# State increments in three groups of 32 columns, and at another place in the order of work

## The chip, the cores and the metric

One core of a Trainium2 chip. The metric is the device time of one execution in microseconds. Before the change it is 877.85 us, the median of three runs (878.96, 877.85, 876.50).

## The reference

Three stages, all in fp32. The first is a linear attention with a complex decay per position and channel, over 4 batches, 8 heads, 768 positions and a head width of 48. For each batch and head a complex 48 x 48 state is carried along the positions:

```
a = (a_re, a_im) * min(|a|, 0.999) / (|a| + 1e-6)
S(t) = a(t) * S(t-1) + outer(k(t), v(t))        # rows of S are scaled by a, complex
y(t) = q(t) @ real(S(t))
```

The heads' outputs stand beside one another, 384 wide, for 3072 tokens. The second stage is `elu(x @ w_in) @ w_out` with an inner width of 2048, the third `max(x @ w1, x @ w2, x @ w3) @ w_out` with an inner width of 768.

## The kernel before

**Attention.** The positions are cut into six chunks of 128. Each chunk has four batches, called rows, and two rows make a unit: 12 units, 24 rows. `n` counts rows and `u` units; the two rows of a unit are `a` (first) and `b` (second). Within a chunk the decay is split into magnitude and angle (scans, logarithm, arctangent, sines on ScalarE, VectorE and GpSimd), `q` and `k` are scaled and turned by it and go through DRAM to come back as columns `qt` and `kt`, 96 partitions (48 real, 48 imaginary) for each head. For one row TensorE then does four blocks:

- scores (`scores`, 32 matmuls): `kt` by `qt`, in column groups of 32, into two PSUM banks `s0` and `s1`. VectorE copies them through a mask into `sc` (`masked`).
- `k` back in rows (`k_rows`, eight transposes) into two banks; ScalarE copies them into `kr`, 128 positions x 8 heads x 96 (`kr_evac`).
- outputs (`outputs`, 32 matmuls, 16 in the first chunk): `sc` by the values `vv`, and the state `st` by `qt`, in column groups of 32, into a bank `y`. ScalarE and VectorE split it into a high part `xh` and a low part `xl`.
- the increment of the state (`increment`): for each of 8 heads one matmul with `kr` of that head, 128 x 96, as the stationary operand and 64 or 48 columns of `vv` as the moving one, into a bank `inc`. VectorE adds it to the state (`state_add`). The rows of the last chunk need none, so 20 of the 24 rows have one.

An fp32 matmul leaves two records in the trace, each with a weight load: an increment 16, the scores 64, the outputs 64 or 32. All of them come from one helper, so their line is L1750; transposes are L1765.

**First MLP.** It runs on TensorE between these blocks. `first(g)` makes 128 inner columns for one tile of tokens (9 matmuls of 512 columns, or 18 of 256 while the first two half tiles run), ScalarE and VectorE make the elu (`ge`, `gh`), GpSimd the low part `gl`, and `second(g)`, two steps later, multiplies by `w_out`. Each product is three fp32r matmuls with high and low parts.

**Order of work.** It is written out by hand. Each kind of attention work has an offset in the table `AT` (units 0 and 1 have tables of their own, `AT_FIRST` and `AT_SECOND`); work `what` of unit `u` stands at position `x = 16 u + AT[what]`. Every engine walks through the positions in order. On TensorE the positions are spread over the halves between `first(g)` and `second(g-2)`: in the first half tiles about one and a half a half, later one a half. At one position TensorE does, in this order, transposes, scores, outputs, increment of whatever is due there. On VectorE the position's work comes behind the elu of its step: masks first, then `x_low`, then `state_add`, then the rest.

**PSUM ring.** The attention blocks share three banks (5 to 7) in a ring. The order of turns is taken from the table too: `filling` waits until the block three turns earlier in the same bank has been copied out. An increment also waits until both `kr` copies of its row are done, and for `vv`. The load of `vv` for the next unit waits on SyncE's queue until outputs and increments of this unit are made.

**Second MLP.** It follows from about 600 us on, and TensorE is nearly always busy there.

Of the kernel before, what the change touches and what calls it, by code (L numbers as in the profile page):

```python
# [19 lines left out]
def build(nc, q, k, v, a_re, a_im, w_in, w_out, w1, w2, w3, w_fin, out):  # L20
# [9 lines left out]
    D2 = 2 * D  # L30
# [20 lines left out]
    QUAD = 32  # L51
# [9 lines left out]
        "scan_phi": -8, "reduced": -6, "decayed_a": -8, "decayed_b": -8, "sines": -4, "rotate_q_a": -4, "rotate_k_a": -2,  # L61
        "rotate_q_b": 1, "rotate_k_b": 4, "state_decay": 2, "s_a": 6, "s_b": 10, "kr_a": 7, "kr_b": 11, "masked_a": 5,
        "masked_b": 10, "kr_evac_a": 7, "kr_evac_b": 11, "state_decayed_a": 6, "state_decayed_b": 6, "y_a": 7, "y_b": 11,
        "inc_a": 9, "inc_b": 15, "state_add_a": 9, "state_add_b": 15, "x_high_a": 8, "x_low_a": 8, "x_high_b": 12,
        "x_low_b": 12, "load_a": -22, "load_q": -7, "load_k": -7, "load_v": 7, "store_q_a": -3, "load_qt_a": -1,
        "store_k_a": -2, "load_kt_a": 2, "store_q_b": 2, "load_qt_b": 8, "store_k_b": 8, "load_kt_b": 9, "store_ends": -6,
        "load_ends": -4, "tile": 13, "negative": -13, "small": -15,
# [68 lines left out]
    with ctx:  # L136
        def sb(name, shape, dt=f32, c=ctx):
            return c.enter_context(nc.sbuf_tensor(name, shape, dt))
# [73 lines left out]
        kr = sb("kr", [P, H, D2], f32, s1)  # L212
# [192 lines left out]
        def keeps(n):  # L405
            return n < (NU - UPC) * PAIR
# [16 lines left out]
        def filling(pe, what, n):  # L423
            z = place[what, n]
            if z >= RING:
                pe.wait_ge(free[z % RING], z // RING)
            return bank[ATT + z % RING], full[z % RING]
# [6 lines left out]
        def emptied(eng, what, n):  # L434
            z = place[what, n]
            eng.wait_ge(free[z % RING], z // RING + 1)
# [7 lines left out]
        def unit_of(n):  # L444
            return n // PAIR
# [1302 lines left out]
        def _(pe):  # L1748
            def mm(dst, lhsT, rhs, start, stop, onto=False):
                return nc.tensor.matmul(dst, lhsT, rhs, start=start, stop=stop, skip_group_check=onto)  # L1750
# [30 lines left out]
            def increment(n):  # L1781
                e = n % 2
                if not keeps(n):
                    return
                emptied(pe, "kr0", n)
                emptied(pe, "kr1", n)
                pe.wait_ge(l_v, 16 * (unit_of(n) + 1))
                dst, done = filling(pe, "inc", n)
                for h in range(H):
                    cols = slice(h // 2 * DP, h // 2 * DP + DS) if h % 2 == 0 else slice(h // 2 * DP + DS, h // 2 * DP + DP)  # L1790
                    last = mm(dst[0:D2, cols], kr[:, h, :], values(e)[:, cols], True, True)
                last.then_inc(done, 1)

            def values(e, turned=False):
                return vv[:, e, int(turned)].rearrange("p j d -> p (j d)")
# [65 lines left out]
            def attention(x):  # L1861
                def now(what):
                    return at(x, what) is not None

                if now("kr_a"):
                    k_rows(PAIR * at(x, "kr_a"))
                if now("kr_b"):
                    k_rows(PAIR * at(x, "kr_b") + 1)
                if now("s_a"):
                    scores(PAIR * at(x, "s_a"))  # L1870
                if now("s_b"):
                    scores(PAIR * at(x, "s_b") + 1)
                if now("y_a"):
                    outputs(PAIR * at(x, "y_a"))
                if now("y_b"):
                    outputs(PAIR * at(x, "y_b") + 1)
                if now("inc_a"):
                    increment(PAIR * at(x, "inc_a"))
                if now("inc_b"):
                    increment(PAIR * at(x, "inc_b") + 1)  # L1880
# [118 lines left out]
```

## Time and profile before

| | |
|---|---|
| median of three runs | 877.85 us |
| the profiled execution's own time | 876.35 us |
| its span | 874.6 us |
| TensorE busy | 801.5 us, 92% |
| VectorE, ScalarE, GpSimd busy | 599.7, 573.9, 356.1 us |
| chain that ended last | TensorE 79%, ScalarE 9%, VectorE 6%, issue 4% |

The span runs from the first instruction to the last; 1.75 us of the execution lie around it. A busy TensorE is not TensorE at its peak: the records of matmuls overlap, so the step from one start to the next is read, not the duration. "Idle before" at the end of a row is what the engine waited, and for whom. The chain of waits goes from the last instruction back to what released it.

### The profile page before, as it was taken

What the parts mean: (1) busy time and instruction counts of PE and PEld (TensorE: products, weight loads), DVE (VectorE), ACT (ScalarE), POOL (GpSimd) and SP (SyncE); (2) the same over time, 40 slices, a digit from 0 to 9 for tenths busy, and PEclk for the clock granted to TensorE, in tenths of its full rate; (3) what the DMA queues carried; (4) which work ended last, traced back from release to release, by engine and by line L of the source; (5) the groups of instructions that cost most, each with busy time, mean ns of one, the idle gap of its engine ahead of it and who ended that gap; (6) DMA issues with size and microseconds to landing.
All of it is one profiled execution on the core that took longest, in us unless ns stands there. A gap on an engine that the chain in (4) does not pass through costs nothing.

```text
span 874.6 us, 18258 instructions
## 1 busy us (share of the span) xinstructions
PE 801.5 (92%) x6952; PEld 720.3 (82%) x6952; DVE 599.7 (69%) x985; ACT 573.9 (66%) x982; POOL 356.1 (41%) x315
## 2 busy tenths in 40 slices
PE   0177989999999999999999999998899999999998
PEld 0166979888888888888888888887799999999998
DVE  6678886857575757575757433998877777777771
ACT  7778877787878777877777634666645545545541
POOL 3055543534444443434343522333861441451450
PEclk9997999999999999999999999999999999999999
DMA  8675162727262726272625534014002002101001
GB/s 330 152 211 188 56 206 69 228 76 224 74 188 74 224 74 188 75 223 74 188 74 190 142 100 145 1 55 144 1 1 83 28 1 76 34 1 55 1 1 55
DMA packets 77319, 94.20 MB, mean 108 GB/s; under 512 B 15920, under 2 KB 60592, under 8 KB 77104
## 3 DMA queue, kind: packets, MB, share of 16 engines
q1 hardware_dynamic: 77232, 93.04, 34.6%
q8 instruction: 55, 0.90, 0.5%
q14 instruction: 32, 0.26, 0.1%
HBM read 64.63 MB, written 28.39 MB: 106 GB/s over the span
## 4 chain that ended last, share of the span: by engine, by line
PE 79%; ACT 9%; DVE 6%; issue 4%; DMA 1%; POOL 1%; SPq 0%; DVEq 0%; ACTq 0%; POOLq 0%
PE bank L1750 78%; ACT t L919 4%; PE bank L1765 1%; ACT ge L919 1%; DVE t L1221 1%; DVE t L1218 1%; DMA ai<-in_a_im 1%; DVE sc L1356 1%; ACT gh L919 1%; DVE tm L1221 1%; ACT tm L919 1%; DVE st L1221 0%; DVE qp L1221 0%; DVE ge L1218 0%; ACT sn L919 0%
## 5 line engine op out<-in xcount | busy, mean ns | idle before, releaser
L808 POOL TENSOR_TENSOR gl<-ge,gh 128x512 fp32r<-128x512 f32 x96 | 134.6, 1405 | 250.4 <-ACT gh L919 249.8
L1750 PE MATMUL bank<-xh,wih 128*128 128x512 f32 (+1 forms) x336 | 125.4, 373 | 2.2 <-DVE xl L1221 1.3
L1750 PE MATMUL bank<-gh,woh 128*128 128x512 f32 (+1 forms) x336 | 124.8, 371 | 2.6 <-POOL gl L808 2.6
L1218 DVE SCALAR_TENSOR_TENSOR ge<-ge,bank 128x512 f32<-128x512 f32 x96 | 65.8, 685 | 87.3 <-ACT ge L919 86.2
L1750 PE MATMUL bank<-xl,wih 128*128 128x512 f32 (+1 forms) x336 | 122.5, 365 | 0.0
L1750 PE MATMUL bank<-xh,wil 128*128 128x512 f32 (+1 forms) x336 | 122.4, 364 | 0.0
L1750 PE MATMUL bank<-gl,woh 128*128 128x512 f32 (+1 forms) x336 | 120.8, 360 | 0.0
L1750 PE MATMUL bank<-gh,wol 128*128 128x512 f32 (+1 forms) x336 | 120.7, 359 | 0.0
L919 ACT ACTIVATE ge<-bank 128x512 f32<-128x512 f32 x96 | 56.8, 592 | 79.3 <-PE bank L1750 76.1
L919 ACT ACTIVATE t<-t 128x768 f32<-128x768 f32 (+1 forms) x117 | 91.7, 790 | 10.5 <-DVE t L1221 3.2
L919 ACT ACTIVATE tm<-bank 128x384 f32<-128x384 f32 x120 | 55.4, 493 | 62.6 <-DVE had L1221 31.3
L805 POOL TENSOR_TENSOR tm<-tg,tm 128x384 f32<-128x384 f32 x48 | 51.6, 1078 | 105.0 <-ACT tm L919 96.7
L1221 DVE TENSOR_TENSOR tm<-tm,bank 128x384 f32<-128x384 f32 x96 | 52.9, 551 | 52.9 <-PE bank L1750 29.5
L1750 PE MATMUL bank<-yh,z03h 128*128 128x384 f32 x240 | 81.8, 341 | 7.4 <-DVE tm L1221 4.8
L919 ACT ACTIVATE gh<-ge 128x512 fp32r<-128x512 f32 x96 | 60.1, 626 | 42.2 <-DVE ge L1218 27.1
L1750 PE MATMUL bank<-yh,z03l 128*128 128x384 f32 x240 | 80.5, 335 | 0.0
L1750 PE MATMUL bank<-yl,z03h 128*128 128x384 f32 x240 | 80.4, 335 | 0.0
L1750 PEld LDWEIGHTS bank<-gh,woh 128*128 128x128 f32 x336 | 63.4, 189 | 16.3 <-issue 4.3
L1750 PEld LDWEIGHTS bank<-xh,wih 128*128 128x128 f32 x336 | 65.4, 194 | 13.0 <-issue 1.9
L1750 PE MATMUL bank<-qt,kt 96*32 96x32 f32 (+3 forms) x1536 | 35.6, 251 | 44.0 <-DMA kt<-k_cols 36.6
L1750 PEld LDWEIGHTS bank<-qt,kt 96*32 96x32 f32 x1536 | 32.9, 119 | 50.8 <-issue 50.2
L1750 PEld LDWEIGHTS bank<-xh,wil 128*128 128x128 f32 x336 | 65.3, 194 | 9.6
(124 smaller groups left out, 1969.0 us busy)
## 6 DMA issues: line engine op xcount, KB each, us to landing
vv<-in_v SPq DMA_DIRECT2D x12, 896.0 KB, 7.3
q_cols<-qp SPq DMA_DIRECT2D x24, 384.0 KB, 2.9
k_cols<-kp SPq DMA_DIRECT2D x24, 384.0 KB, 3.9
qt<-q_cols SPq DMA_DIRECT2D x24, 384.0 KB, 4.4
kt<-k_cols SPq DMA_DIRECT2D x24, 384.0 KB, 3.9
qd<-in_q SPq DMA_DIRECT2D x12, 384.0 KB, 5.7
kd<-in_k SPq DMA_DIRECT2D x12, 384.0 KB, 6.7
x_cols<-x2s SPq DMA_DIRECT2D x6, 768.0 KB, 5.1
```

The source lines that it names most:

```text
L805: return nc.gpsimd.tensor_tensor(dst, a, b, op)
L808: return nc.gpsimd.tensor_tensor(dst, whole, high.bitcast(f32), ALU.subtract)
L919: return nc.scalar.activation(dst, src, f, **kw)
L1218: return nc.vector.scalar_tensor_tensor(out=dst, in0=a, scalar=s, in1=b, op0=op0, op1=op1)
L1221: return nc.vector.tensor_tensor(dst, a, b, op)
L1356: nc.vector.copy_predicated(sc[:, HB * z:HB * z + HB, :], mask[:, :, :].bitcast(i32), src[:, :].rearrange("p (h t) -> p h t", t=P)).then_i ...
L1750: return nc.tensor.matmul(dst, lhsT, rhs, start=start, stop=stop, skip_group_check=onto)
L1765: last = nc.tensor.transpose(dst[:, h * D2:(h + 1) * D2], kt[:, n % 2, HB * z + h, :], ident[0:D2, 0:D2])
```

## The change

Two edits. Each head's one matmul with 96 stationary columns becomes three matmuls of 32, each into its own 32 partitions of the same bank and with the same moving columns. And in the table `AT` the increment of the first row goes from offset 9 to 10, where the second row's scores stand (and stand ahead of it at the same position); that of the second row from 15 to 11, behind the second row's outputs. `state_add` goes along, to 10 and 13. The tables of units 0 and 1 stay. The ring's order of turns follows: the first increment's turn now comes behind both score banks of the second row.

```diff
-        "inc_a": 9, "inc_b": 15, "state_add_a": 9, "state_add_b": 15, "x_high_a": 8, "x_low_a": 8, "x_high_b": 12,
+        "inc_a": 10, "inc_b": 11, "state_add_a": 10, "state_add_b": 13, "x_high_a": 8, "x_low_a": 8, "x_high_b": 12,
...
-                    last = mm(dst[0:D2, cols], kr[:, h, :], values(e)[:, cols], True, True)
+                    for i in range(D2 // QUAD):
+                        rows = slice(QUAD * i, QUAD * (i + 1))
+                        last = mm(dst[rows, cols], kr[:, h, rows], values(e)[:, cols], True, True)
```

`D2` is 96 and `QUAD` 32.

## Rows read from the trace of the kernel before

**Rows 1.** The page, TensorE's busy tenths in 40 slices of the span.
```profile
PE   0177989999999999999999999998899999999998
```

**Rows 2.** Waits of TensorE from 62 to 182 us: total, times, longest.
```profile
PE bank L1750 <- DVE xl L1221: 1.3, 1, 1.3
```

**Rows 3.** Busy time by engine in a stretch of 44 us, then clock and DMA.
```profile
300.00:344.00 44.00, 44.00 (x450) 36.82 (x448) 27.75 (x45) 33.62 (x50) 18.66 (x17) 1.00 0.44 130
```

**Rows 4.** Timeline of TensorE around a first row's increment: start, duration, what.
```profile
301.58 0.39 PE L1750 MATMUL bank<-xh,wil 128*128 128x512 f32 x1
301.81 1.48 PE L1750 MATMUL bank<-vv,kr 128*96 128x64 f32 x16
303.11 0.48 PE L1750 MATMUL bank<-gh,woh 128*128 128x512 f32 x1
303.43 0.40 PE L1750 MATMUL bank<-gl,woh 128*128 128x512 f32 x1
303.67 0.40 PE L1750 MATMUL bank<-gh,wol 128*128 128x512 f32 x1
```

**Rows 5.** Timeline of TensorE, a second row's outputs, first and last group.
```profile
309.54 0.43 PE L1750 MATMUL bank<-sc,vv 128*32 128x128 f32 x8
...
311.11 0.40 PE L1750 MATMUL bank<-qt,st 96*32 96x128 f32 x8
311.44 0.50 PE L1750 MATMUL bank<-gh,woh 128*128 128x512 f32 x1
```

**Rows 6.** Timeline of TensorE, a second row's scores and what follows.
```profile
305.36 1.32 PE L1750 MATMUL bank<-qt,kt 96*32 96x128 f32 x64
306.61 0.50 PE L1750 MATMUL bank<-xh,wih 128*128 128x512 f32 x1
306.94 0.39 PE L1750 MATMUL bank<-xl,wih 128*128 128x512 f32 x1
```

**Rows 7.** Timeline of ScalarE, copies of the second row's transposes.
```profile
310.15 0.85 ACT L919 ACTIVATE kr<-bank 128x384 f32<-128x384 f32 x2
```

**Rows 8.** Chain of waits in unit 1: start, us, what.
```profile
79.20 0.09 issue
79.29 13.15 PE bank L1750 x152
```

**Rows 9.** Timeline of VectorE: state addition of one row, masks of the next.
```profile
303.90 0.61 DVE L1221 TENSOR_TENSOR st<-bank,st 96x448 f32<-96x448 f32 x1
306.21 1.38 DVE L1356 COPY_PREDICATED sc<-mask,bank 128x512 f32<-128x512 int32 x2 [1.69 <-PE bank L1750]
```

**Rows 10.** Timeline of TensorE, increment of unit 3's second row.
```profile
187.41 1.48 PE L1750 MATMUL bank<-vv,kr 128*96 128x64 f32 x16
```

**Rows 11.** Timeline of TensorE, end of unit 3's outputs.
```profile
179.32 0.43 PE L1750 MATMUL bank<-qt,st 96*32 96x128 f32 x8
181.01 0.50 PE L1750 MATMUL bank<-xh,wih 128*128 128x512 f32 x1 [1.26 <-DVE xl L1221]
```

**Rows 12.** Chain of waits in unit 2.
```profile
124.69 10.14 PE bank L1750 x147
...
136.48 4.33 PE bank L1750 x82
```

**Rows 13.** Timeline of VectorE in unit 2, the elu ahead of the masks.
```profile
133.29 0.66 DVE L1218 SCALAR_TENSOR_TENSOR ge<-ge,bank 128x512 f32<-128x512 f32 x1
```

**Rows 14.** Chain of waits in unit 0.
```profile
48.56 4.61 PE bank L1750 x48
...
53.20 0.63 DVE st L1366
```

**Rows 15.** Timeline of VectorE, two of its splits of weights.
```profile
53.96 2.75 DVE L1221 TENSOR_TENSOR wil<-wir,wih 128x1536 fp32r<-128x1536 f32 x1
...
70.06 1.75 DVE L1221 TENSOR_TENSOR wil<-wir,wih 128x1536 fp32r<-128x1536 f32 x1
```

**Rows 16.** Timeline of GpSimd beside the first of them.
```profile
51.65 3.44 POOL L808 TENSOR_TENSOR wol<-wor,woh 128x1536 fp32r<-128x1536 f32 x1
```

## The prediction

> **What bounds the kernel now.** Read first the row of slices: TensorE is busy nine tenths or more in nearly every slice behind the sixth [rows 1]. Then its waits. From 62 to 182 us it waits for DMA, VectorE, ScalarE and GpSimd in turn; the 1.3 us for `xl` is the last of these [rows 2]. From 182 to 595 us the same view names no wait at all, and in a 44 us stretch (one unit, two rows) TensorE is busy all 44.00 us, ScalarE 33.6 and VectorE 27.8 [rows 3]. So there are two regimes: behind 182 us a microsecond taken from TensorE's stream is a microsecond of the end, so long as the others follow; ahead of it only what lies on the chain of waits counts. Of the 20 increments (ten units keep their state) seven start before 182 us and 13 behind.
>
> **What one increment costs where it stands.** It is alone between two full-array streams: last matmul ahead at 301.58, increment at 301.81, next stream at 303.11 [rows 4]. The normal step of that stream is 0.23, so the block takes 1.30 us, 81 ns for each of 16 records (an fp32 matmul leaves two). The stream behind starts slowly: 0.32 and 0.24 for its first two steps in place of 0.23 and 0.23, 0.10 to 0.11 lost. Together **1.41 us**.
>
> **What it costs in three groups.** 24 matmuls, 48 records, each with 32 stationary columns and 64 or 48 moving ones, 56 in the mean. No such row exists; the nearest are the outputs and the scores, which use 32-column groups too. The outputs do eight records of 128 columns, two for each of four groups, in 0.224 us (309.54 to 311.11 is seven such steps) [rows 5]: 0.112 us for one record of all groups. The new block is 16 such rounds of three groups. In proportion to columns that is 16 x 0.112 x 56/128 = 0.78 us, the lower bound. The scores do 16 rounds with 80 columns in the mean in 1.25 us, the way out to the next stream included [rows 6], 0.078 a round. The line through both gives 0.061 at 56 columns, 0.98 us, the upper bound. The way out is counted twice in that: behind the outputs 0.33 pass in place of 0.22, so 0.11 is not streaming; without it the scores take 0.071 a round and the line gives 0.051, 0.81 us. I take **0.80 us**.
>
> The second edit puts each block where the array is already in 32-column groups: the first row's behind the second row's scores, the second row's behind its outputs. The outputs alternate blocks of 128 and of 96 stationary rows with no loss between [rows 5], so I count nothing for entering, and the slow start behind the block is one that the scores and outputs have already (0.33 in [rows 6] is the second step behind the scores). A steady increment gains 1.41 - 0.80 = **0.61 us** (0.43 to 0.63 by the bounds).
>
> The Trainium skill (TensorE: Matmul & The Clock Gate, section LDWEIGHTS) has the load cost as columns over 1.2 GHz: three loads of 32 cost what one of 96 costs, so the block would not get shorter. By that rule the 48 loads alone take, as an estimate from the page, 1.28 us, and a steady increment would gain near 0.1. The trace disagrees: the scores' 64 loads with their matmuls take 1.25 us [rows 6], 20 ns each, where the rule has 27.
>
> **New waits.** *ScalarE's copies.* The second row's increment used to come four positions later; now it needs both `kr` copies straight behind the outputs. ScalarE ends them at 310.15 + 0.85 = 311.00 [rows 7], and 0.09 passes from such a copy to TensorE (79.20 to 79.29 [rows 8]); the outputs leave TensorE free at about 311.33. The cover is 0.24 us, thin. In proportion the later units look alike. If ScalarE is later, TensorE stands for the difference with the second products queued behind it; I count nothing (bounds 0 and 0.3 a unit). *Bank ring.* The second row's outputs now need the bank of the first increment, freed by VectorE's state addition, which moves behind the two masks. They end at 306.21 + 1.38 = 307.59, and 0.61 more makes 308.2 [rows 9]; the outputs start at 309.54, and later still with 0.80 in front: covered. The transposes now need the masks that the outputs needed anyway, with 2.1 us of first-layer products between. *SyncE's queue.* The load of `v` waits for an earlier increment; its place in the queue is unchanged, and it starts no sooner than the stores ahead of it allow. GpSimd's list does not change.
>
> **The sum, stage by stage.**
> - Units 4 to 9, 12 increments, none waiting: 12 x 0.61 = 7.3 us (5.2 to 7.6). The others follow: a unit shortens by 1.2 us, and ScalarE has 10 us free in it.
> - Unit 3, second row: now at 187.41 [rows 10], behind all waits. It moves into a hole: the outputs' last group starts at 179.32 and TensorE then stands 1.26 us for `xl`, until 181.01 [rows 11]. 0.80 fits. What it waits for, the copies of x, does not hang on the increment, so 181.01 stays and the whole 1.4 us is gained (0.9 if the block overruns).
> - Unit 3, first row: nothing. The chain from 161 to 179 runs through VectorE, whose work is only reordered.
> - Unit 2 lies on the chain in two pieces [rows 12]. The first increment sits in the 10.14 us of TensorE, 124.69 to 134.83, that the masks wait for, but VectorE itself is free only at 133.29 + 0.66 = 133.95 [rows 13]. The masks start 0.9 earlier, end at 135.3; then the state addition (0.61 [rows 9]) stands before the outputs by the ring, so they start about 136.1 in place of 136.48. Behind them, at the end of the 4.33 us that follow on TensorE, 0.80 of the second increment is now in front of the first-layer products that ScalarE waits for at 140.8. Net a **loss** of 0.4 us (0 to 0.8). From there ScalarE carries the chain to 159 us, so the 1.41 us freed at its old place only lengthens TensorE's wait for `kt`.
> - Unit 1, first row: heads the 13.15 us of TensorE from 79.29 to the transposes [rows 8]; gains 0.5 (0 to 0.6). Second row: not on the chain, 0.
> - Unit 0, first row: VectorE copies the state at 53.20 as soon as TensorE is through [rows 14], and its records go at half the pace there (the outputs' 32 and its 16 take the 4.6 us ahead of it). About 1.1 could go. But the next VectorE operation, `wil` at 53.96, takes 2.75 where a free one takes 1.75; GpSimd's `wol` runs from 51.65 to 55.09, and 55.09 + 1.6 is when `wil` ends [rows 14 to 16]. Starting earlier it would, I think, only be held longer, so 0 (0 to 1.1). Second row: 0.
>
> Sum: 7.3 + 1.4 - 0.4 + 0.5 = **8.8 us**. The profiled execution took 876.35 (span 874.6, 1.75 around it), 1.5 below the median of 877.85; its own time would become 867.5. On the median's footing I predict **869.0 us**. The bounds give 5.2 + 0.9 - 0.8 = 5.3 to 7.6 + 1.4 + 0.6 + 1.1 = 10.7, that is 867.1 to 872.6; the wait for `kr` at its upper bound would take 1.8 more in six units, and the spread of a median (876.5 to 878.96) adds about 1 us either way.
>
> **Rivals.**
> - *Weight loads go one after another*, at a pace of columns alone: 81 ns for 96 columns [rows 4] is 27 for 32, the block stays 1.30, a steady increment gains 0.1. 12 x 0.1 + 1.4 in the hole, less about 0.9 in unit 2, is 1.8: 876 us. Against: the scores' 64 loads in 1.25 us [rows 6], 20 ns each. Chance 0.06. The page named above would have it so.
> - *The three groups run one behind the other, slower than before*: all three have the same 128 rows, and should their matmuls not overlap, a block is 48 x 0.112 x 56/128 = 2.35 us, 0.94 more than the 1.41. It decides from 29 ns a record on. Units 4 to 9: +11.3; unit 2 about +2.8; unit 1 +0.9; unit 3 overruns the hole, -0.6: 892 us. Against: the outputs' four groups, equal rows, 28 ns a record at more than twice the columns. Chance 0.04.
> - *TensorE gets free and another engine or a transfer fills the time* in the steady units, as ahead of 182 us: only the hole and unit 1 remain, 876 us. For: ScalarE's thin 0.24. Against: 10 us free in 44. Chance 0.05.
> - *More of the early increments count*: unit 0, unit 1's second row and no loss in unit 2: 3 us more, 866. For: they are on or beside the chain. Against: the holds named above. Chance 0.10.
>
> **The numbers.** Forecast 0.75, with its own range 866.5 to 872.5. A measurement here tells 0.3%, 2.6 us. Faster: forecast, the fourth rival and a little of the others, 0.87; same 0.09; slower 0.04. The range of 865.5 to 873.5 leaves out the first three rivals and a tail.
>
> **What would show it.** 48 records an increment, blocks of 0.8 us behind scores and outputs, from 0.78 to 0.98; no full-array stream broken elsewhere; TensorE without waits from 182 on, above all none for ScalarE's `kr`; its wait for `xl` near 181 us kept and an increment inside it; a longer wait for `kt` near 159. A block of 1.3 us or more, or waits between 182 and 460, would prove the forecast wrong.

## The result, and the profile after

| | before | after |
|---|---|---|
| median of the runs | 877.85 us | 872.41 us (869.98 to 872.64) |
| ratio to the kernel before, 95% interval | | 0.9941 (0.9923 to 0.9958) |
| the profiled execution's own time | 876.35 us | 871.99 us |
| its span | 874.6 us | 870.3 us |
| TensorE busy, records | 801.5 us, 6952 | 791.2 us, 7592 |

The kernel is faster by 0.6%, inside the range given (its upper end is 872.5), but 3.4 us above the forecast of 869.0. The two profiled executions differ by 4.36 us where the sum had 8.8. So the question is where 4.4 us went.

First the new blocks. The timeline of TensorE after the change, a first row's increment behind the second row's scores (unit 9); it answers to [rows 4, 6]. Columns: start, duration, what.

```profile
432.05 1.32 PE L1750 MATMUL bank<-qt,kt 96*32 96x128 f32 x64
433.19 0.97 PE L1750 MATMUL bank<-vv,kr 128*32 128x64 f32 x48
434.09 0.50 PE L1750 MATMUL bank<-xh,wih 128*128 128x512 f32 x1
434.43 0.40 PE L1750 MATMUL bank<-xl,wih 128*128 128x512 f32 x1
```

From the scores to the next stream 2.03 us pass (2.034 by the trace's unrounded starts), where the scores alone took 1.25 [rows 6]: the block costs 0.78. The next view is the second row's increment behind its outputs, the same kernel and engine; it answers to [rows 5].

```profile
307.70 0.42 PE L1750 MATMUL bank<-sc,vv 128*32 128x128 f32 x8
...
309.26 0.40 PE L1750 MATMUL bank<-qt,st 96*32 96x128 f32 x8
309.48 0.97 PE L1750 MATMUL bank<-vv,kr 128*32 128x64 f32 x48
310.38 0.50 PE L1750 MATMUL bank<-gh,woh 128*128 128x512 f32 x1
```

The next stream starts 1.12 behind the last group of the outputs where it was 0.33, so the block costs 0.79. Of the 12 blocks of units 4 to 9, eight cost 0.78 to 0.79 and three 0.83, 0.87 and 0.91. The last, at 222.68, costs 0.85 and, ahead of its outputs, 0.26 of a wait for a bank of the ring. All 12 together take 10.0 us where 12 x 1.41 = 16.9 stood before: 6.9 saved.

The hole at the end of unit 3, again TensorE's timeline; it answers to [rows 11].

```profile
179.28 0.40 PE L1750 MATMUL bank<-qt,st 96*32 96x128 f32 x8
179.50 0.96 PE L1750 MATMUL bank<-vv,kr 128*32 128x64 f32 x48
181.01 0.50 PE L1750 MATMUL bank<-xh,wih 128*128 128x512 f32 x1 [0.55 <-DVE xl L1221]
```

The increment lies in the stall, what is left of the wait for `xl` is 0.55, and the products start at 181.01 in both traces.

Now what is new. TensorE's waits from 182 to 585 us in the kernel after (whom it waited for: total, times, longest), where the same view of the kernel before has no row:

```profile
PE bank L1750 <- ACT x2s L919: 3.3, 4, 1.0
PE bank L1750 <- DVEq L1370: 0.3, 1, 0.3
```

`x2s` is the result of the first MLP's `second` for one tile of tokens; it is copied from its banks in three pieces, the first and the third by ScalarE, the second by VectorE, and the next tile's `second` products need these banks. The four waits lie at the end of units 3, 5, 7 and 9. One of them, on TensorE, and the chain of waits that leads to it (start, us, what):

```profile
274.56 0.39 PE L1750 MATMUL bank<-xh,wil 128*128 128x512 f32 x1
...
278.64 0.39 PE L1750 MATMUL bank<-xh,wil 128*128 128x512 f32 x1
279.80 0.47 PE L1750 MATMUL bank<-gh,woh 128*128 128x512 f32 x1 [0.77 <-ACT x2s L919]
280.11 0.39 PE L1750 MATMUL bank<-gl,woh 128*128 128x512 f32 x1
```

```profile
273.82 1.15 PE bank L1750 x5
...
274.99 0.61 ACT ge L919
275.60 0.02 issue
275.62 0.63 ACT ge L919
276.25 0.74 ACT t L919
...
277.83 0.83 ACT t L919
278.66 0.52 ACT gh L919
279.18 0.49 ACT x2s L919
```

The reader is to see a chain of 4.7 us on one engine: the relu and the exponential of a tile's last inner columns, three activations `t` that belong to the decay of the next chunk, the high part `gh`, then the first copy, 274.99 to 279.67. ScalarE starts it the moment TensorE has the products ready (it waited 0.24 for them; the last of them starts at 274.56), and then has no pause until the copy. In the kernel before, the same place on TensorE and on ScalarE:

```profile
275.29 0.39 PE L1750 MATMUL bank<-xh,wil 128*128 128x512 f32 x1
275.52 1.48 PE L1750 MATMUL bank<-vv,kr 128*96 128x64 f32 x16
...
280.78 0.39 PE L1750 MATMUL bank<-xh,wil 128*128 128x512 f32 x1
281.10 0.47 PE L1750 MATMUL bank<-gh,woh 128*128 128x512 f32 x1
```

```profile
276.30 0.58 ACT L919 ACTIVATE ge<-bank 128x512 f32<-128x512 f32 x1
...
280.37 1.07 ACT L919 ACTIVATE x2s<-bank 128x512 f32<-128x512 f32 x2
```

The same chain, as long, 276.30 to about 280.9; but there the second row's increment, at offset 15, stood on TensorE (275.52) between the products that ScalarE starts from and the tile's end. Its 1.41 us were the cover. Even so the step at the boundary is 0.315 by the starts in place of 0.227: the chain ended 0.09 late already. Not all of the cover came back as a wait, because ScalarE now begins sooner: 0.43 us behind the start of the last of these products, where before, still busy with `gh`, it began 1.01 behind it. 1.41 + 0.09 - 0.58 is 0.92, and the step of 1.16 is 0.93 over a normal one. After the change the step is 1.16 three times, and TensorE is held 1.15 us more than normal once (192.75): 3 x 0.85 + 1.15 = 3.7 us dearer than before. The periods of the units show it: 43.1, 42.8 and 42.8 us for units without such a boundary, 44.0, 43.8 and 43.8 for those with one; before, all took 44.0 to 44.2.

### The profile page after: what moved, and what is told of

It is laid out like the page before. It is cut to its first block, busy times and chain, and to the rows that moved or that the text cites. A ratio compares the mean times of both kernels' runs of the same rounds, so it can differ in the third digit from the quotient of the medians.

```text
span 870.3 us, 19538 instructions
## 1 busy us (share of the span) xinstructions
PE 791.2 (91%) x7592; PEld 711.0 (82%) x7592; DVE 607.3 (70%) x985; ACT 574.5 (66%) x982; POOL 357.5 (41%) x315
## 4 chain that ended last, share of the span: by engine, by line
PE 75%; ACT 10%; issue 5%; DVE 5%; POOL 2%; DMA 1%; SPq 0%; another core or an unknown queue 0%; ACTq 0%; DVEq 0%; POOLq 0%
PE bank L1750 74%; ACT t L919 4%; ACT ge L919 2%; PE bank L1765 1%; DMA ai<-in_a_im 1%; DVE t L1218 1%; POOL gl L808 1%; DVE sc L1356 1%; POOL t L805 1%; ACT gh L919 1%; DVE t L1221 1%; ACT L922 1%; ACT tm L919 1%; DVE tm L1221 0%; DVE had L1221 0%
## 5 line engine op out<-in xcount | busy, mean ns | idle before, releaser
L808 POOL TENSOR_TENSOR gl<-ge,gh 128x512 fp32r<-128x512 f32 x96 | 132.5, 1383 | 245.8 <-ACT gh L919 245.4
L1750 PEld LDWEIGHTS bank<-xl,wih 128*128 128x128 f32 x336 | 65.2, 194 | 8.8
```

The lines of the kernel that those rows point to most:

```text
L808: return nc.gpsimd.tensor_tensor(dst, whole, high.bitcast(f32), ALU.subtract)
```

## The experiments

Theory A is the account above: the blocks are as short as forecast, and moving the second row's increment uncovers ScalarE's chain. The rivals of each run stand in its expectation. The stretch from the products near 181 us to unit 10's scores serves as a yardstick, because it repeats to 0.1 us (282.44 and 282.34 in two profiled executions of the kernel after), while whole times spread by 2 us and more. The ratios are against the kernel before in the same set of runs:

| kernel | stretch, us | against before | ratio of times (95%) |
|---|---|---|---|
| before | 286.93 | | |
| the change | 282.44, 282.34 | -4.5 | 0.9941 (0.9923 to 0.9958), 0.9932 (0.9909 to 0.9955) |
| groups alone | 284.25 | -2.7 | 0.9977 (0.9967 to 0.9986) |
| places alone | 288.80 | +1.9 | 1.0039 (1.0025 to 1.0053) |
| change, copies early everywhere | 277.74 | -9.2 | 0.9919 (0.9905 to 0.9933) |
| change, unit 2 at old places | 282.31 | -4.6 | 0.9951 (0.9934 to 0.9968) |
| change, copies early behind 182 us | 277.78 | -9.15 | 0.9888 (0.9863 to 0.9913) |
| before, the same early copies | 286.32 | -0.6 | 0.9980 (0.9964 to 0.9996) |
| change, group by group | 296.26 | +9.3 | 1.0104 (1.0073 to 1.0134) |

**The groups alone.** The kernel before with the loop of the change, at the old offsets.

```diff
-                    last = mm(dst[0:D2, cols], kr[:, h, :], values(e)[:, cols], True, True)
+                    for i in range(D2 // QUAD):
+                        rows = slice(QUAD * i, QUAD * (i + 1))
+                        last = mm(dst[rows, cols], kr[:, h, rows], values(e)[:, cols], True, True)
```

> The matmuls in three groups, all four offsets as before. Theory A (a block costs its rounds, and a lone one pays the way into and out of the 32-column form itself): 0.09 in, 0.75 from first to last start, 0.14 out and 0.11 in the next step, 1.10 us in place of 1.41, so 0.31 for each of 13 increments behind 182 us, less the four that stand ahead of a tile boundary where TensorE then waits for ScalarE's copies of x2: 9 x 0.31 = 2.8 us, 875.0 us. Rival B (the place alone matters): 877.8 us. Rival C (the groups alone matter and lone blocks cost 0.8): 13 x 0.6, 870 us.

Measured 874.47 against 876.21, a ratio of 0.9977. A lone block in groups, TensorE's timeline:

```profile
301.66 0.39 PE L1750 MATMUL bank<-xh,wil 128*128 128x512 f32 x1
301.98 0.99 PE L1750 MATMUL bank<-vv,kr 128*32 128x64 f32 x48
302.90 0.50 PE L1750 MATMUL bank<-gh,woh 128*128 128x512 f32 x1
303.23 0.40 PE L1750 MATMUL bank<-gl,woh 128*128 128x512 f32 x1
```

It costs 1.13 us: 0.09 to enter (0.32 instead of 0.23), 0.92, and 0.12 of slow start behind it. So of the gain of a steady increment, 0.62 to 0.63, the groups alone bring 0.28, and 0.34 more come only once the block stands beside other 32-column work. Waits for `x2s` appear here too, but 0.2 us each, three times: the cover is 0.28 thinner.

**The places alone.** The change with the one matmul of 96 columns for a head. Against the kernel before, only the table differs:

```diff
-        "inc_a": 9, "inc_b": 15, "state_add_a": 9, "state_add_b": 15, ...
+        "inc_a": 10, "inc_b": 11, "state_add_a": 10, "state_add_b": 13, ...
```

> The four offsets of the change, matmuls with 96 columns as before. Theory A: a block still takes 1.30 us and only the slow start behind it, 0.1 us, is shared: 12 x 0.1 = 1.2, some 0.4 from the hole near 181 us, and 0.9 lost in unit 2, where 1.3 us stand ahead of the products that ScalarE waits for: 877 us (876 to 878). Rival B (the places bring the gain): 873 us.

Measured 879.74, a ratio of 1.0039: slower than before. TensorE's waits from 183.5 to 585 us and one of them:

```profile
PE bank L1750 <- ACT x2s L919: 3.3, 4, 1.0
```

```profile
280.05 0.39 PE L1750 MATMUL bank<-xh,wil 128*128 128x512 f32 x1
281.21 0.47 PE L1750 MATMUL bank<-gh,woh 128*128 128x512 f32 x1 [0.77 <-ACT x2s L919]
```

Four waits of the same lengths as with the whole change. They come from the move, not from the groups. I had expected 877. The block of 96 columns gains almost nothing behind the scores (1.35 in place of 1.41 with its slow start), some 0.7 us over 12 blocks, and I had missed the waits' price of 3.7.

**The copies earlier, everywhere.** The change, with VectorE taking the first two of the three copies right behind its elu, without waiting for ScalarE's chain; ScalarE keeps the last. Counts of the semaphores follow (not shown).

```diff
+                        if g == begins(t) + AHEAD - 1:
+                            x2_copy(t - 1, 0)
+                            x2_copy(t - 1, 1)
```

> The changed kernel, and at the tile boundaries VectorE copies x2's first two thirds directly behind the elu of the step before, where ScalarE copied the first and VectorE the second behind later work; ScalarE keeps the third. Theory A (the missing 4 us of the forecast were lost at four tile boundaries, where the second products wait for ScalarE's copy, 1.0 + 3 x 0.77 us of wait and some 0.1 of slow start each): these waits go, 3.5 us, 868.9 us, and TensorE has no wait of over 0.4 us from 182 to 590. Rival D (ScalarE or VectorE is the limit over the whole stretch): the wait moves to the elu or to gl and the time stays at 872.4 us.

Measured 868.99, a ratio of 0.9919. The stretch is 9.2 us shorter than before, 4.7 shorter than with the change alone, and TensorE has no wait in it. The whole time gained less than that. In this trace the copies in unit 2 stand in front of VectorE's masks, the transposes there wait 2.1 us for them where the change has 1.5, and the products near 181 us start at 182.51. But the unaltered change starts them at 182.97 in its second trace (below), so that this is the reason is not shown.

**Unit 2 at its old places.** The change, with a table of its own for unit 2, to see whether its moved blocks cost time ahead of 182 us.

```diff
+    AT_THIRD = dict(AT, inc_a=9, inc_b=15, state_add_a=9, state_add_b=15)
```

> The changed kernel with the old four offsets in unit 2 alone, still in three groups. Theory E (in unit 2 the transposes wait 1.5 us for the masks, the granted clock falls to 0.53 and the outputs take 3.2 in place of 1.7 us, which eats a lead of 1.7 us): the transposes wait under 0.3 us, the outputs take 1.7, and the lead is kept to the end: 870.9 us. Rival F (the chain of VectorE through unit 3 pins 181 us whatever unit 2 does): 872.4 us, within 0.7.

Measured 871.95, a ratio of 0.9951 against 0.9941 for the change: nothing gained. The transposes still wait (1.09 us), the outputs behind them still run at half pace, and the products start at 138.48 and 181.11 (138.40 and 181.01 with the change). So neither the wait nor the half pace comes from the moved blocks; theory E, that they cost time there, falls, and its rival F fits. A row of the stretch in question (busy time of TensorE, its loads, VectorE, ScalarE and GpSimd, then the granted clock, DMA share and GB/s):

```profile
135.30:138.30 3.00, 3.00 (x64) 2.98 (x64) 2.29 (x4) 1.53 (x4) 2.04 (x2) 0.54 0.00 0
```

**The copies earlier, behind 182 us alone.** As in the run with early copies everywhere, but only for tiles whose boundary lies behind 182 us: the four at which TensorE waited, and a fifth near 531 us, where it did not.

```diff
+            def early(c):
+                return 1 <= c < TILES - 1
...
+                        if g == begins(t) + AHEAD - 1 and early(t - 1):
+                            x2_copy(t - 1, 0)
+                            x2_copy(t - 1, 1)
```

> The changed kernel with the early copies of x2 on VectorE at the four boundaries behind 182 us alone; the first boundary, in unit 2, stays as in the changed kernel. Theory A (3.7 us lost at these four boundaries; the early copies in unit 2 held the masks there and gave 1.5 us back): first-layer products at 181 us as in the changed kernel, no wait of over 0.4 us from 182 to 585, and 3.5 us less than the changed kernel. Rival H (the early part has its own spread of 1 to 2 us whatever is done there, and the copies in unit 2 cost nothing): as with early copies everywhere, 2.0 us less.

Measured 867.60 against 877.58, a ratio of 0.9888: 1.1% faster than the kernel before and 3.9 us less than the change in the same set of runs. Its ratio is the lowest of this study. VectorE's copies and TensorE's tile boundary in it:

```profile
276.48 1.28 DVE L1411 COPY x2s<-bank 128x512 f32<-128x512 f32 x2
```

```profile
277.61 0.39 PE L1764 MATMUL bank<-xh,wil 128*128 128x512 f32 x1
277.84 0.39 PE L1764 MATMUL bank<-gh,woh 128*128 128x512 f32 x1
278.07 0.39 PE L1764 MATMUL bank<-gl,woh 128*128 128x512 f32 x1
```

The step at the boundary is 0.23, that of an unbroken stream. The four waits are gone and 4.7 us of the stretch with them: the 3.7 from above, 0.6 that the boundaries cost before the change already (next run), and some 0.4 in steps that I did not follow.

**The same copies in the kernel before.** To tell whether they are a gain of their own.

> The kernel before with the same early copies at the same four boundaries. Theory A (before the change the second row's increment stood between the last first-layer products and the boundary and covered ScalarE's way to the copies, so that only 0.09 us showed): 0.3 us less, no difference that can be measured. Rival I (the copies are late in any order, the early copies are worth 3 us by themselves): 3 us less.

Measured 875.73, a ratio of 0.9980, and 0.6 us in the stretch. The units with a boundary now take 44.0 us like the others, where they took 44.2. So at most 0.6 of the 4.7 us is the copies' own; the rest exists only where the increment has been moved away, and rival I, which expected some 3 us here, falls.

**Group by group.** The change, with the loops of the increment exchanged, so that the 16 records of one group of columns run one behind the other.

```diff
-                for h in range(H):
+                for i in range(D2 // QUAD):
...
-                    for i in range(D2 // QUAD):
+                    for h in range(H):
```

> The changed kernel with the loops over groups and heads exchanged: all 8 heads of one group of 32 columns, then those of the next. Theory A (a block is 0.79 us because three neighbours in the stream go to three groups and overlap; each group by itself needs 56 or 43 ns a record): 48 x 0.049 = 2.4 us a block, 1.6 more, 13 x 1.6 = 21 us behind 182 us, some of it in the waits that are there: 888 us. Rival J (TensorE reorders far enough ahead, or the records are bound by their issue): 0.8 to 1.0 us a block, 872 to 875 us.

Measured 887.02, a ratio of 1.0104. TensorE's timeline:

```profile
308.86 1.32 PE L1750 MATMUL bank<-qt,kt 96*32 96x128 f32 x64
310.04 2.19 PE L1750 MATMUL bank<-vv,kr 128*32 128x64 f32 x48
312.15 0.50 PE L1750 MATMUL bank<-xh,wih 128*128 128x512 f32 x1
```

The same 48 records take 2.11 us in place of 0.90, 44 ns each. What makes the block short is that consecutive matmuls go to different groups of columns; rival J falls. In the change three neighbours also share their moving columns, and the exchange undoes that too; but four neighbouring scores differ in both operands, go to four groups and take 20 ns a record with more columns [rows 6], so sharing is not what a short block needs.

**The change again**, unaltered, in the same set as the last three.

> The changed kernel itself, to be compared on the same chip: 0.994 of the kernel before, as measured already, for every theory.

Measured 871.53, a ratio of 0.9932 (0.9909 to 0.9955). In its trace the products of [rows 11] start at 182.97, where the first trace of the same kernel has 181.01, and the stretch behind is 0.1 us off. So what happens ahead of them differs by 2 us between executions of one kernel. Unit 2 differs as well: the transposes wait 1.48 us as in the first trace, but the outputs behind them run at full pace.

## Why the prediction was right, and where it failed

**Right.** The block: 0.78 to 0.79 us in eight of 12, against a forecast of 0.80 (0.78 to 0.98), the others 0.83 to 0.91. The rival "weight loads go one after another" does not hold: 48 records in 0.78 us are 16 ns each. The Trainium skill (TensorE: Matmul & The Clock Gate, section LDWEIGHTS) has a load cost its columns over 1.2 GHz, as an estimate 27 ns for 32 columns. The traces disagree with that where neighbours lie in different groups: 16 ns a record, its matmul included. Where they lie in the same group, the 44 ns a record do not tell load and matmul apart. The hole: 1.4 us forecast; the stretch up to unit 4's scores gains only 0.13, since the first of the new waits (192.75) lies in it, and 1.30 with the copies moved. The wait for `kr`, at which I had looked hardest, stayed away but for some 0.1 us once, and the bank ring cost 0.26 once. The early units: net 0.1 forecast, and the products at 181.01 in both traces. That agreement proves little, for the mark moves by 2 us between executions; and within it my terms were not what happened: the outputs of unit 2 did not start near 136.1 but at 134.19, 2.3 us ahead of before, and 1.4 of that went because they ran at a low clock, 0.9 to the increment now in front of the products, which start at 138.40 (138.38 before). TensorE's wait near 159, forecast to grow, went from 1.97 to 1.02 us. What units 0 to 2 contribute stays open.

**Failed.** The step is "Units 4 to 9, 12 increments, none waiting: 12 x 0.61 = 7.3 us ... The others follow: a unit shortens by 1.2 us, and ScalarE has 10 us free in it." Of the 7.3, 6.9 was saved on TensorE's stream: eight blocks gained 0.62 to 0.63, the other four 0.3 to 0.58. The others did not follow: at four tile boundaries 3.7 us came back as waits for ScalarE. 6.9 + 1.3 - 3.7 is 4.5, and the stretch gave 4.5. With the copies moved, the same stretch gave 9.15, 0.6 of it the copies' own, so 8.5 against the 8.7 that I had forecast for it: the terms were right, and the cover was what I had not counted.

Ten microseconds free in 44 is a mean. It says nothing of the place where ScalarE's chain of 4.7 us is longer than what TensorE has to do beside it. The third rival named this mechanism, "another engine or a transfer fills the time", and I put it at 0.05 against that same mean; it came true at four places, not in all units. The trace of before held the sign: TensorE's stream broken by 0.09 us at 281.10, the first `second` of a tile. The view of waits names none from 182 us on there, and I took that for slack. The right question for a block that is moved is what else was hidden under it at its old place: the relu, the exponential, three activations, `gh` and the copies of ScalarE.

The forecast's test "TensorE without waits from 182 on" thus failed, and by the prediction's own words waits between 182 and 460 "would prove the forecast wrong": they came at 192.75, 279.80, 366.48 and 453.04. The price in the ring's and `kr`'s terms went to a third resource that had no term: the banks of `second`. That the time still fell into the range of 866.5 to 872.5, by 0.09 us, is luck: the range was wide for dearer blocks and a late `kr`, which hardly came, and not for this wait.

## What to carry to other kernels

A block that costs time on the bound engine may also be the time in which another engine finishes: before it is moved or shortened, list what each of the other engines does beside it, and measure the margin at the next point where the bound engine needs them, to a hundredth of a microsecond. Free time of an engine is a number for a stage, not for a period. And small matmuls are worth ordering so that neighbours go to different column groups (0.90 against 2.11 us here), next to other work in 32-column groups (a cost of 0.78 against 1.13).

## What the runs showed of the hardware

*The order of column groups*: with the loops exchanged a block of 48 records of small matmuls took 2.11 us in place of 0.90, with the same rows, loads and moving columns in all.

*The granted clock after a wait.* In the kernel after, the outputs of unit 2 take 3.0 us from first to last start where before they take 1.54. The rows for the same stretch, after and then before:

```profile
134.10:137.60 3.50, 3.41 (x70) 3.44 (x73) 2.77 (x4) 1.55 (x4) 2.54 (x3) 0.53 0.01 0
```

```profile
134.10:137.60 3.50, 3.23 (x113) 3.00 (x117) 3.09 (x5) 1.41 (x3) 3.50 (x4) 1.00 0.43 112
```

The granted clock is 0.53, near the lower of its two levels, 1.2 GHz; TensorE had stood 1.48 us for the masks and then done eight transposes. The kernel before had its low stretch earlier (0.76 over 124 to 131 us), and unit 2 at its old places did not avoid it (0.54). In the second trace of the unaltered change it did not come: after the same wait of 1.48 us and the same eight transposes, the outputs took 1.54 us from first to last start at full clock.

```profile
137.60:139.40 1.80, 1.70 (x62) 1.70 (x65) 1.69 (x2) 0.49 (x1) 1.58 (x2) 1.00 0.01 0
```

So a lead that the chain gains ahead of a wait was lost behind it in one execution and not in the other, and the wait alone does not explain it; what does stays open.
